# Position hits of the first unit read their ruler from PSUM; seven gather blocks accumulate side by side

**Profile.** The page is one execution under the profiler, slowest core; times in us unless marked ns, Lnnn a source line. Parts: engine busy times, 40 slices in busy tenths (PEclk is TensorE's granted clock), DMA queues, the critical chain, the costliest instruction groups (busy, mean ns, idle before and its releaser), DMA issues.

```text
span 612.4 us, 14323 instructions
## 1 busy us (share of the span) xinstructions
PE 558.9 (91%) x5880; PEld 454.6 (74%) x5892; DVE 407.5 (67%) x718; ACT 343.9 (56%) x585; POOL 398.6 (65%) x245
## 2 busy tenths in 40 slices
PE   1689999999999958499999999889999999999995
PEld 0257667666776648499999999767888888888884
DVE  6678878878777578334444444887978597955551
ACT  1165565565556633277646568666775657564542
POOL 6097898998988957989999798603322532244323
PEclk9999999999999988799999999997999999999999
DMA  5986678668648913798768688990000100001001
GB/s 154 239 194 173 135 184 198 137 156 220 131 94 227 402 60 136 200 278 319 261 218 286 233 297 297 308 380 29 1 1 1 70 0 1 1 18 52 0 1 69
DMA packets 59872, 94.34 MB, mean 154 GB/s; under 512 B 30432, under 2 KB 35104, under 8 KB 58784
## 3 DMA queue, kind: packets, MB, share of 16 engines
q1 hardware_dynamic: 57888, 87.12, 48.7%
q0 software_dynamic: 1920, 6.31, 2.7%
HBM read 76.98 MB, written 6.30 MB: 136 GB/s over the span
## 4 chain that ended last, share of the span: by engine, by line
PE 70%; POOL 15%; DVE 6%; issue 3%; ACT 3%; DMA 2%; SPq 1%; POOLq 0%; DVEq 0%; ACTq 0%
PE psum L902 11%; PE psum L910 10%; POOL probs_lo L1700 7%; PE psum L944 5%; PE psum L945 5%; PE psum L853 4%; PE psum L855 4%; PE psum L854 4%; PE psum L826 4%; PE psum L828 4%; PE psum L827 4%; PE psum L646 3%; POOL sorted_x L1766 2%; PE psum L647 2%; PE psum L666 2%
## 5 line engine op out<-in xcount | busy, mean ns | idle before, releaser
L1798 POOL TENSOR_TENSOR s_rest<-gv,s_high 128x512 fp32r<-128x512 f32 x36 | 54.2, 1507 | 144.7 <-ACT s_high L1220 144.7
L1700 POOL TENSOR_TENSOR probs_lo<-probs 128x768 bf16<-128x768 f32 x80 | 118.5, 1497 | 35.9 <-ACT probs L1052 35.6
L1722 POOL TENSOR_TENSOR low<-ring 128x2048 bf16<-128x2048 f32 x37 | 131.9, 3600 | 8.5 <-DMA ring<-in_moe_w 8.5
L1052 ACT ACTIVATE probs<-psum 128x384 f32<-128x384 f32 x192 | 92.5, 489 | 67.2 <-PE psum L647 64.7
L1308 DVE TENSOR_REDUCE psum<-psum 128x1 f32<-128x768 f32 x96 | 88.6, 960 | 19.0 <-PE psum L632 18.6
L902 PE MATMUL psum<-cols_high,parts 128*128 128x512 f32 x288 | 79.2, 399 | 4.4 <-DVE gv L1639 2.9
L1080 ACT ACTIVATE hT<-psum 128x512 bf16<-128x512 f32 x80 | 47.4, 598 | 53.7 <-PE psum L828 53.7
L1504 DVE SCALAR_TENSOR_TENSOR hT<-psum,hT 128x512 bf16<-128x512 f32 x80 | 53.7, 689 | 31.8 <-ACT hT L1080 30.7
L853 PE MATMUL psum<-hT,ring 128*128 128x0 bf16 x320 | 68.0, 236 | 2.8 <-DVE hT L1504 1.4
L854 PE MATMUL psum<-hT,ring 128*128 128x0 bf16 x320 | 68.0, 235 | 0.0
L855 PE MATMUL psum<-hT,low 128*128 128x0 bf16 x320 | 68.0, 235 | 0.0
(11 more groups left out here) (224 smaller groups left out, 1456.5 us busy)
## 6 DMA issues: line engine op xcount, KB each, us to landing
ring<-in_moe_w SPq DMA_DIRECT2D x20, 2048.0 KB, 9.2
pair_in<-in_qk SPq DMA_DIRECT2D x8, 1152.0 KB, 5.9
head<-in_qk SPq DMA_DIRECT2D x16, 384.0 KB
head<-in_qk SPq DMA_DIRECT2D x32, 192.0 KB, 6.0
head<-pair_in SPq DMA_DIRECT2D x32, 192.0 KB, 3.0
value<-in_v SPq DMA_DIRECT2D x16, 192.0 KB, 6.2
ring<-in_moe_w_gate SPq DMA_DIRECT2D x4, 768.0 KB, 10.6
ring<-in_moe_w_val SPq DMA_DIRECT2D x4, 768.0 KB, 11.7
```

The lines of the kernel that those rows point to most:

```text
L1052: nc.scalar.activation(probs[h % 2][:, t, half * HALF:(half + 1) * HALF], bank(ST_BANK + n % 2)[:, 0:HALF], ACT.Exp, scale=SCALE).then_inc ...
L1700: G.tensor_tensor(probs_lo[par][:, t, :], probs[par][:, t, :], probs_up[par][:, t, :], ALU.subtract)\
L1722: G.tensor_tensor(half_of(lower, k, side), half_of(whole, k, side), half_of(high, k, side), ALU.subtract)\
```

**Starting point.**

| what | value |
|---|---|
| measured time, median of 3 runs | 612.07 us (611.61 to 612.25) |
| the profiled execution's own time | 614.19 us |
| its span | 612.4 us |
| mean granted clock of TensorE | 0.979 of full |
| PE busy | 558.9 us (91%) |
| PE weight load busy | 454.6 us (74%) |
| VectorE (DVE) busy | 407.5 us (67%) |
| GpSimd (POOL) busy | 398.6 us (65%) |
| ScalarE (ACT) busy | 343.9 us (56%) |
| chain that ended last | PE 70%, POOL 15%, DVE 6%, issue 3%, ACT 3%, DMA 2% |

**Reference program.**

```python
attn_out = _attn_ref(**attn_kwargs)              # 2 x 8 heads, 768 rows, head width 64
x = attn_out.transpose(0, 2, 1, 3).reshape(B * S, H * D)   # 1536 tokens x 512
# _moe_ref
logits = x @ w_gate
expert_idx = np.argmax(logits, axis=1)
for e in range(8):
    mask = expert_idx == e
    xe = x[mask]
    h = np.maximum(xe @ w1[e], 0.0)
    ye = h @ w2[e]
    out[mask] = gate_w[mask, None] * ye
# _moe2_ref
xn = x / rms * rms_g
g = xn @ w_gate
return (g * sigmoid(g) * (xn @ w_val)) @ w_out
```

**Modification.** ScalarE copies the ruler from SBUF into PSUM bank 7 after the last head's sum has been taken from that bank, and VectorE then forms the hits from this copy (bank 7, fp32) and not from SBUF. The gather accumulates blocks 0 to 6 tile by tile along with the hits; block 7, whose bank holds the ruler until the last hit is formed, follows with its 12 products. The earlier zeroing of PSUM by VectorE leaves bank 7 out. The order of GpSimd's and the DMA queues' work is the same.

```diff
--- before.py
+++ after.py
@@ -380,6 +380,7 @@
         rden_ready = sem("rden_ready")
         logits_taken = sem("logits_taken")
         ruler_in = sem("ruler_in")
+        ruler_ready = sem("ruler_ready")
         one_hot_ready = sem("one_hot_ready")
         gathered = sem("gathered")
         first_columns = sem("first_columns")
@@ -794,14 +795,13 @@
             pe.wait_ge(row_lo_ready, NH)
             for t in range(TT):
                 pe.wait_ge(one_hot_ready, t + 1)
-                for m in range(KD):
+                for m in range(T_BANK):
                     last = gather(m, t)
                     if t == TT - 1:
                         last.then_inc(gathered, 1)
-            for m in range(KD, 2 * KD):
-                for t in range(TT):
-                    last = gather(m, t)
-                last.then_inc(gathered, 1)
+            for t in range(TT):
+                last = gather(T_BANK, t)
+            last.then_inc(gathered, 1)
             def hidden(u, f):
                 k, m = item_of_hidden(u), KF * u + f
                 if f == 0:
@@ -1061,6 +1061,9 @@
                         place_maxima(h + 1)
 
             keep_high(NH - 2)
+            act.wait_ge(ruler_in, 16)
+            act.wait_ge(vsum_ready, NH)
+            copy(bank(T_BANK), columns[:, :]).then_inc(ruler_ready, 1)
 
             act.wait_ge(logits_taken, 1)
             act.wait_ge(row_lo_ready, NH - 2)
@@ -1397,7 +1400,7 @@
             normalize(NH - 2)
             dve.wait_ge(u_free, NH - 1)
             V.memset(xT[:, 2 * KD * NTOK:2 * KD * NTOK + WMAX], 0.0)
-            V.memset(psum[:, U_BANK:T_BANK + 1, 0:HALF], 0.0)
+            V.memset(bank(U_BANK)[:, 0:HALF], 0.0)
             own.link(V.reduce_sum(L[:, T:TT, :].rearrange("p t e -> p (t e)"),
                                   logit_parts[:, T:TT, :, 0:HEADS - 1].rearrange("p t e h -> p (t e) h"), AX.X))
             first_split(3)
@@ -1460,9 +1463,9 @@
                 V.reciprocal(rows_out[:, b * T:(b + 1) * T, DM], pick[:, b * T:(b + 1) * T]).then_inc(gate_ready, 1)
             V.tensor_copy(pos[:, :], posf[:, :]).then_inc(pos_ready, 1)
 
-            dve.wait_ge(ruler_in, 16)
+            dve.wait_ge(ruler_ready, 1)
             for t in range(TT):
-                V.tensor_scalar(one_hot[:, t, :], columns[:, :], posf[:, t:t + 1], None, ALU.is_equal).then_inc(one_hot_ready, 1)
+                V.tensor_scalar(one_hot[:, t, :], bank(T_BANK), posf[:, t:t + 1], None, ALU.is_equal).then_inc(one_hot_ready, 1)
             own.link(V.memset(tabf[:, :], 0.0))
             own.link(V.tensor_scalar(kept[:, :], extra_end[:, E - 1:E], -1.0, float(NTOK), ALU.mult, ALU.add))
             own.link(V.tensor_tensor(tabf[:, T_START:T_START + E], first, extra_first[:, :], ALU.subtract))
```

**Predicted.** The prediction took GpSimd, not the gather, to set the time at this seam. The unit would end 3.4 to 4.6 us sooner; 612.07 - 3.4 = 608.7 us, range 607.2 to 610.8.

**Effect.** Run time went up by 3.8%.

The changed kernel takes 635.17 us (median; 632.93 to 636.27), the kernel before 612.16 us in the same rounds: a ratio of 1.0375, 95% interval 1.0358 to 1.0392. It is 23.0 us slower.

The account below looks back on a forecast made before the run.

Parts of the forecast that it names:

- The failed step: Hits reading PSUM: slower, 0.65 us each, 7.8 us together, but hidden by TensorE's 96 gather products, which last 10 us.
- scatters that end sooner: GpSimd's scatters before the first unit: end 2.96 us sooner, so the weight split behind them ends at 249.6, not 252.6.
- The first term of the gain: GpSimd's first scatter: no longer held by VectorE's SBUF reads, 0.96 us in place of 3.92, saving 2.96 us.
- The later start of TensorE: First unit: hidden(0, 0) starts at 244.8, not 242.0; its first four blocks end at 248.9, still before the split.
- the clock's loss: TensorE after its 6.5 us idle: slow products lose about 1.6 us, saved if idle before hidden(0, 4) nearly vanishes.
- The rival named: GpSimd's first scatter: PSUM reads hold it as much, 7 us, split 3 us later, 615 us; chance of slower 0.06.
- a fifth block that starts 3 us sooner: First unit's hidden(0, 4) on TensorE: can start when the weight split ends, at 249.6 instead of 252.6.

**Why the prediction was wrong.**

It forecast 608.7 us (607.2 to 610.8), faster with a chance of 0.87; the kernel takes 635.17 us, 23.0 us more than before. The main cause is one VectorE instruction, the product of two small SBUF tensors in the table that describes the units. It took 25.52 us in place of 0.17, because GpSimd kept it out with seven back-to-back weight splits (each forms the low parts of a piece of the weights). TensorE stood idle for 24.5 us behind it. With one added wait, so that the splits begin only when the table is finished, the same kernel took 609.23 us beside 610.64 of the kernel before: the stall is the whole loss and more.

- **The failed step: the hits (VectorE's comparisons of the ruler, the numbers 0 to 511, with the token positions) get slower, "but TensorE, whose 96 gather products last 10 us, still hides that".** Their cost was sized well (7.8 us together forecast, 8.0 measured), and TensorE did hide nearly all of it: with the new gather order its first block starts 14.0 us after the first hit with the ruler in SBUF, 14.4 us in the changed kernel. But only TensorE was asked. VectorE's own queue stands behind the hits: the unit table, then the low parts that TensorE needs before its fifth block. It moved 3.15 us later (the table begins 7.94 us after the first hit, 4.79 before), and that brought the table into GpSimd's splits.
- **The same error from the other side: scatters that end sooner counted as pure gain.** On GpSimd the splits follow the scatters (twelve indirect DMAs), so they came sooner too. The prediction knew that the two engines can hold each other, but took it only as VectorE holding GpSimd, and did not ask what GpSimd would hold. In the first profile of the kernel before the table's last step with two SBUF operands ended 5.85 us ahead of the splits, and the scatters took 2.8 us longer than in the changed kernel. A second profile of the same kernel, without the long first scatter, has a margin of 3.76 us and scatters only 0.6 us longer. Either way the sum is nothing left: 5.85 - 3.15 - 2.78 = -0.08 us, or 3.76 - 3.15 - 0.62 = -0.01 us. Most of what the change itself used up is the slower hits' part. Whether that part would do it alone was not tried.
- **That lateness is enough by itself, if it is large.** The kernel before, with 10 us of reductions put between hits and table and nothing else, took 640.48 us, with a stall of 25.64 us on another instruction of the table. With the changed kernel's hits put back to SBUF it took 609.38 us; with its gather order put back (four of the eight blocks along with the hits, not seven) it stayed at 633.97 us.
- **The stall is as long as GpSimd's unbroken run.** When one split was let through and the rest waited for the table, it lasted 4.21 us and the time was 611.53 us.
- **The first term of the gain was mis-sized.** The 2.96 us, from a first scatter held for 3.92 us, came from one profile. In the changed kernel that hold was gone (1.12 us), but a second profile of the kernel before had three scatters of 1.2 us and no long one: the twelve took 15.65 us there and 15.03 us with the ruler in PSUM, 0.6 us less. With the ruler in PSUM, the wait for the table and the old gather order, the kernel took 610.60 us beside 611.61, a ratio of 0.9989 (0.9974 to 1.0004): no gain that can be told.
- **The later start of TensorE, from seven banks finished at once, counted as a cost to be hidden, is where a gain lies.** TensorE starts the first unit later, waits 2.2 us for the split where it waited 4.1, and keeps the higher clock (1.00 granted, where the kernel before had 0.51 in the same 6 us). With the new order alone, ruler in SBUF, the kernel took 609.76 us beside 611.61 (0.9975, 0.9959 to 0.9991). The prediction foresaw that the clock's loss might be saved. It did not foresee that the saving would be cut: 2.9 us saved in the first unit, 1.9 us in the time, because the second unit waits for staged rows, whose transposing DMA does not end sooner.
- **The rival named was the wrong one.** It had PSUM reads hold GpSimd and gave 615 us. Nothing of it was seen: scatters next to PSUM hits took 0.96 to 1.12 us.

That the kernel with the added wait lies inside the predicted range (609.23 us) is luck. It gains 1.4 us, where 3.4 were forecast, and not by a fifth block that starts 3 us sooner: that block starts 20.40 us after the first hit, where the kernel before had 20.39 us in its second profile.

The Trainium skill (SBUF — State Buffer, "Who interferes with whom") tells of both directions: a VectorE instruction with two SBUF inputs contends with a GpSimd one that reads SBUF, `tensor_scalar` can take both ports, `tensor_reduce` never contends on this chip. These traces agree on each (25.5, 19.8 and 0.70 us). The same section of the Trainium skill says that whoever issues first has the ports for the whole instruction; here the waiting instruction was not let in between seven instructions either, so the time lost was their sum. By the Trainium skill's section alone, with one split of 3.60 us as the holder, one would estimate a stall of that length; the measured 25.5 us decides.

Open: in the changed kernel the stalled product's recorded start (246.40) is 0.56 us ahead of the first split's (246.96), although it needs 0.17. The lead is 0.56 us too with one split let through, and 0.68 us with the added reductions. When the hold begins, against GpSimd's record, was not tried, so the margins above are good to half a microsecond at best. Nor was it settled why the first profile had one long held scatter and later ones three short ones.

**What to carry to other kernels.**

When an instruction gets slower or faster, follow its own engine's queue behind it, and look at which instructions of VectorE and GpSimd come to overlap that did not before. A VectorE instruction with two SBUF operands, or an fp32 `tensor_scalar` within SBUF, that meets a run of back-to-back GpSimd instructions which work on SBUF can cost the whole run, here 25 us for 8 elements per partition; one semaphore wait that puts GpSimd's run behind it cost 0.69 us. A margin of a few microseconds that nothing enforces is a dependency: write it as one. The profile books such a stall as busy time: look for one tiny instruction that lasts until another engine's run ends. And take a margin or a hold from more than one profile.

**What had not been expected of the hardware.**

- GpSimd does not let a held VectorE instruction in between its own: 25.52, 25.52 and 25.64 us beside seven splits of 24.93 us together, 4.21 us beside one of 3.61, 3.46 us beside one of 3.60.
- Which VectorE instructions are held: a `TENSOR_TENSOR` and a `TENSOR_TENSOR_SCAN` with both operands in SBUF, and a 128x96 fp32 `TENSOR_SCALAR` from SBUF to SBUF (19.80 us). Not held beside splits: reductions of a 128x512 tensor (0.70 us each) and the `SCALAR_TENSOR_TENSOR` that reads one operand from PSUM and one from SBUF (`hT<-psum,hT`, 0.69 us each in the kernel before). GpSimd's scatters, too, did not hold the table's steps with two SBUF operands (0.17 us each).
- The other direction varies between executions of the same code: beside hits from SBUF the first scatter took 3.92 us and the next 0.96 in one profile; in five others the first three took about 1.2 us each. A hold read from one profile is no fixed cost.
- Reading a 128x512 fp32 ruler from PSUM makes the comparison to bf16 0.65 us from start to start (0.74 us long), 0.39 from SBUF (0.48 long).
